# Moving the probabilities-times-v products ahead of the transposes in every slot of a fused attention and two-MLP kernel

**Trace summary.** The page is one execution under the profiler, slowest core; times in us unless marked ns, Lnnn a source line. Parts: engine busy times, 40 slices in busy tenths (PEclk is TensorE's granted clock), DMA queues, the critical chain, the costliest instruction groups (busy, mean ns, idle before and its releaser), DMA issues.

```text
span 1009.4 us, 17176 instructions
## 1 busy us (share of the span) xinstructions
PE 991.1 (98%) x6442; PEld 920.4 (91%) x6442; DVE 488.8 (48%) x1204; ACT 417.3 (41%) x1009; POOL 239.2 (24%) x326
## 2 busy tenths in 40 slices
PE   6999999999999999999999999999999999999998
PEld 3666799999999999999999999999999999999997
DVE  6778877667766776646567443112112112112211
ACT  4657666666655665543344542112112112112111
POOL 7655555444444444336000000000000000000000
PEclk9999999999999999999999999999999999999999
DMA  9333311111111220012013200100000000001001
GB/s 331 138 132 103 106 60 65 64 64 64 64 42 61 64 64 27 1 53 74 2 43 105 84 22 1 32 1 8 24 0 16 16 0 24 7 0 31 0 0 31
DMA packets 23817, 51.04 MB, mean 51 GB/s; under 512 B 2124, under 2 KB 11340, under 8 KB 23752
## 3 DMA queue, kind: packets, MB, share of 16 engines
q1 hardware_dynamic: 23752, 50.19, 15.0%
HBM read 45.30 MB, written 4.87 MB: 50 GB/s over the span
## 4 chain that ended last, share of the span: by engine, by line
PE 93%; DVE 3%; ACT 2%; issue 1%; DMA 0%; DVEq 0%; ACTq 0%
PE ps L615 30%; PE ps L548 20%; PE ps L625 15%; PE ps L563 9%; PE ps L527 4%; PE ps L487 4%; PE ps L473 4%; PE ps L513 4%; PE ps L465 2%; PE ps L503 2%; DVE pT L883 1%; DVE xs L920 1%; DVE probs L865 0%; DVE qb L845 0%; ACT probs L666 0%
## 5 line engine op out<-in xcount | busy, mean ns | idle before, releaser
L615 PE MATMUL ps<-xc,wtile 128*128 128x384 f32 x1728 | 311.1, 336 | 0.0
L615 PEld LDWEIGHTS ps<-xc,wtile 128*128 128x128 f32 x1728 | 301.6, 188 | 5.1
L548 PE MATMUL ps<-xs,wtile 128*128 128x256 f32 x1728 | 228.9, 285 | 2.2 <-DVE xs L920 1.4
L548 PEld LDWEIGHTS ps<-xs,wtile 128*128 128x128 f32 x1728 | 214.2, 190 | 4.2 <-issue 1.6
L1042 DVE TENSOR_TENSOR prod_c<-ps,prod_c 128x384 f32<-128x384 f32 x72 | 40.2, 558 | 293.3 <-PE ps L615 293.3
L625 PE MATMUL ps<-wod,uc 128*128 128x512 f32 x648 | 160.7, 393 | 0.0
L625 PEld LDWEIGHTS ps<-wod,uc 128*128 128x128 f32 x648 | 120.5, 188 | 23.6 <-DVE uc L1045 1.3
L393 POOL TENSOR_SCALAR probs<-probs,row_inv 128x128 f32<-128x128 f32 (+2 forms) x144 | 82.3, 584 | 205.6 <-DVE row_inv L875 205.5
L666 ACT ACTIVATE probs<-probs,row_min 128x128 f32<-128x128 f32 (+2 forms) x144 | 84.1, 585 | 86.5 <-DVE row_min L865 85.8
L563 PE MATMUL ps<-us,w 128*128 128x256 f32 x864 | 115.7, 283 | 1.2 <-DVE us L974 1.2
L563 PEld LDWEIGHTS ps<-us,w 128*128 128x128 f32 x864 | 107.7, 189 | 2.6 <-DVE us L974 1.6
(11 more groups left out here) (80 smaller groups left out, 1024.7 us busy)
## 6 DMA issues: line engine op xcount, KB each, us to landing
qk_raw<-qk SPq DMA_DIRECT2D x32, 608.0 KB, 3.8
w_raw<-w_gv SPq DMA_DIRECT2D x12, 512.0 KB, 3.3
v_raw<-v_l SPq DMA_DIRECT2D x16, 320.0 KB, 4.3
out<-act_T SPq DMA_DIRECT2D x18, 256.0 KB, 2.7
w3T<-w3t SPq DMA_DIRECT2D x8, 512.0 KB, 8.4
w_raw<-w SPq DMA_DIRECT2D x8, 512.0 KB, 4.5
wo_raw<-wo SPq DMA_DIRECT2D x12, 256.0 KB, 2.6
wout<-w_out SPq DMA_DIRECT2D x4, 512.0 KB, 6.2
```

What stands on the lines that cost most here:

```text
L548: mm = pe.matmul(ps[:, up_bank(n), j * CB:(j + 1) * CB], up_w(t, a, j, kt), xs[:, c % 2, b, kt, :], start=(kt == 0 and x == 0), stop=(kt = ...
L615: mm = pe.matmul(ps[:, slot + j, 0:CC], up_w(t, a, j, kt), xc[:, b, kt, :], start=(kt == 0 and x == 0), stop=(kt == KT - 1 and x == 2))
```

**Timings so far.**

| | before |
|---|---|
| median of 3 runs | 1012.06 us (1011.4 to 1014.33) |
| the profiled execution's own time | 1011.94 us |
| its span in the trace | 1009.4 us |
| TensorE (PE) busy | 991.1 us, 98% of the span |
| VectorE (DVE) busy | 488.8 us, 48% |
| ScalarE (ACT) busy | 417.3 us, 41% |
| GpSimd (POOL) busy | 239.2 us, 24% |
| TensorE in the chain that ended last | 93% of the span |

**Reference program.**

```python
scores = (q @ k.T) / sqrt(D) + cum[:, None] - cum[None, :]   # causal, else -1e9
attn   = exp(scores - max); attn = attn / (sum(attn) + 1e-9)
x      = (attn @ v)                  # heads laid side by side: 2304 x 512
x      = (((x @ w1) * (x @ w2)) @ w3) @ w_out          # first block, called B
y      = x / rms(x) * rms_g
out    = (silu(y @ w_gate) * (y @ w_val)) @ wo         # second block, called C
```

**Modification.** In the program of TensorE the call of `probs_v(s - 2)` moves from the end of slot s to a place between the early pieces and `probs_transpose(s - 1)`. The instructions, their number and their semaphores stay the same, and so do the programs of all other engines.

```diff
                 for m in early:
                     b_piece(m)
+                if s >= 2:
+                    probs_v(s - 2)
                 if 1 <= s <= GROUPS:
                     probs_transpose(s - 1)
                 for w in second:
                     w34_piece(w)
                 for m in late:
                     b_piece(m)
-                if s >= 2:
-                    probs_v(s - 2)
```

**After the run.** New time over old: 1.032, so slower.

| | before | after |
|---|---|---|
| median | 1012.16 us (4 runs, 1011.4 to 1014.33) | 1044.77 us (4 runs, 1044.21 to 1046.06) |
| ratio to before | | 1.032, 95% interval 1.0302 to 1.0339 |
| span of the profiled execution | 1009.4 us | 1042.0 us |
| TensorE busy | 991.1 us, 98% | 997.9 us, 96% |
| TensorE in the chain that ended last | 93% | 83% |

The account below looks back on a forecast made before the run. TensorE was taken to bound the kernel; waits of 1.5 and 0.8 us made 2.3 us a set, 26 us over 11.4 sets, lowered to 24 for VectorE catching up: 1036 us, between 1021 and 1050.

Parts of the forecast that it names:

- TensorE has no slack where the change acts, so new waits are added to the end: TensorE, 330 to 450 us: busy for all of 120.00 us, so nothing to win and any new wait lengthens the kernel.
- The wait for the transposed probabilities costs nothing new: The product's wait for `pT_lo` adds nothing, since the transposes that now follow it wait for the same count.
- The sum would be 0.4 us late in one slot and 0.8 in another of every five, and in the second the delay would not grow: From group 21 on, VectorE's output sum ends after the product's new place; 1.2 us a set, 14 us; second may not move.
- The delay of the first slot would grow to about 1.5 us: Late pieces and transposes about a microsecond later push back VectorE's q part, bias pass and sum: 0.4 becomes about 1.5 us.
- the early product costs by delaying all the probabilities' work, the sum being only where it shows: An experiment's rival: later transposes and late pieces cost the time, above 1035 us without the sum's wait; no chance given.
- the prediction's own way to the other side, 1008 us: Sum delayed little; normalisation gains a microsecond before the transposes, clearing waits of the first 23 slots; 0.03 for faster.
- Stalls let VectorE catch up: VectorE regains some time while the product stalls, so the loss was taken as 24 us instead of 26.
- The steady set: Five slots, of which two stall, lose 2.3 us; 11.4 such sets in slots 23 to 79 make 26 us.

**Why the prediction was right.**

The main cause is the wait for the sum of the output. From slot 23 on, the product with v may start only when VectorE has added up the output of the group before, because both use one PSUM bank. VectorE makes that sum in the same slot, behind its bias pass (bias and row minimum of the scores). At the slot's end it had long been done; in the middle of the slot it has not in two of five slots. The number that shows it: with the changed order of TensorE kept and only the copy and the sum taken a slot earlier, the kernel took 1016.94 us instead of 1044.77, so 27.8 of the 32.6 us were this wait and what it brought with it. The earlier sum was not tried with the old order, but it seems to win little by itself: nine sets of five slots averaged 27.55 us with it, 27.60 in the kernel before.

- **TensorE has no slack where the change acts, so new waits are added to the end: right.** It was busy for all of 120 us there before. A set of five slots grew by 2.24 us, the two gaps in its weight loads by 2.29, and the end moved with them.
- **The wait for the transposed probabilities costs nothing new: right, as far as the rows show.** The two large new waits of the trace after are both for the sum (15.3 and 10.4 us).
- **The sum would be 0.4 us late in one slot and 0.8 in another of every five, and in the second the delay would not grow: right.** In the second slot it ended 0.76 us too late, as the trace before had it, and the weights came 0.11 later still. VectorE's low part of q, the q part, which stands ahead of the bias pass, did start 0.40 us later there, but it ended 0.67 us after the GpSimd instruction beside it (0.68 before), and that had not moved in the slot.
- **The delay of the first slot would grow to about 1.5 us, because the late pieces (block B's work behind the transposes) now end later and VectorE reaches its q part and its bias pass through them: right.** The q part started 0.88 us later against the middle of the slot, and the gap in the weight loads became 1.42 us. In the last such slot, which has no q part, it was 0.39. The lateness itself is not what costs. With the sum taken a slot earlier the bias pass stayed as late, and the gap was gone. With the sum taken just ahead of the bias pass the gap fell to 0.33 us and the kernel took 1020.53 us.
- **A rival fell: that the early product costs by delaying all the probabilities' work, the sum being only where it shows.** It would have kept the time above 1035 us without the wait, and it would have cost about 12 us in slots 2 to 22, where the product waits for an older sum. The order changed in those slots alone cost 2.2 us (1014.64 against 1012.41). That also answers the prediction's own way to the other side, 1008 us, by which the earlier product would clear waits of the first slots: they grew.

The time lay in the range of 1021 to 1050 us, 8.8 us above the forecast of 1036. Three terms were mis-sized.

- **"Stalls let VectorE catch up", which took 2 us off: wrong.** The gaps were 1.24 and 0.69 us in the rows of the products in each set from about 200 us to 446 us, with no decline. The likely reason: when TensorE waits, VectorE's next bias pass waits for TensorE's next scores, so nothing is caught up.
- **The steady set was taken for all of slots 23 to 79.** The order changed from slot 31 on alone cost 20.5 us, near the 22 us that 9.8 sets of 2.24 make. But the eight slots ahead of that, 23 to 30, cost about 9.9 us (32.6 less 20.5 and less 2.2 for the first slots, if the parts add), where 1.6 steady sets would have been 3.6. Their four waits for the sum make 6.8 us; the longest was 2.65 us, in a slot whose early piece (block B's work ahead of the product) is empty, and the next, of 1.83 us, came in a slot where the low half of a weight tile (1.21 us) stood ahead of the sum on VectorE. Behind these two waits TensorE's granted clock fell to between 0.50 and 0.68 for about 4 us each, and the clock lost there and around the start of block B was 3.3 us more than before (5.06 against 1.72). The split of the 9.9 us between waits and clock was read from one trace and not tried by itself.
- **The 2.2 us of slots 2 to 22 were left out.** There the longest wait of the scores for the row minimum grew from 1.53 to 2.27 us, without any wait for the sum: the bias pass that makes the minimum stood behind a q part and the low half of a weight tile, and all three came later against TensorE's work. With the smaller waits of this kind the growth was 1.3 us (2.1 to 3.4); the rest of the 2.2 was not traced.

The earlier sum did not bring the time down to that of the kernel before. 4.5 us stayed by the medians, 2.2 of them those first slots. In its trace the delay is 3.4 us where block B starts and 3.3 where its last product with w1 and w2 does, so none of it arose between them. A wait of 2.25 us near 165 us, where the low half of a weight tile on VectorE (1.68 us) delays block B itself, was made good by shorter sets.

The Trainium skill, "Perfetto Trace Analysis", section "Optimization Strategy", says that a gap which keeps repeating on the engine that should be saturated can mean that there is not enough SBUF or PSUM for the next tile. The trace agrees in part: it has such a gap, 1.24 us in each steady set, with a single bank for the output, but the earlier sum removed it with that single bank. A second bank was not tried, since all eight are in use. The Trainium skill's "PSUM — Partial Sum Buffer", section "PSUM bank collisions raise a hardware error", states that two engines may not touch one bank of the same partitions at once, even at disjoint columns, by which half a bank would not serve as the second buffer; no run here shows that.

**What to carry to other kernels.**

Before an instruction is moved forward on a saturated engine, list every semaphore that it waits for, and read in the trace when each is raised against the new place, not the old one: the rows of two slots of the trace before, with a sum that ended 0.41 and 0.76 us after the new place, gave about half of the 2.24 us that a set of five slots lost. Then ask what stands ahead of that producer on its own engine and whether the move delays it further, which here turned 0.41 into a gap of 1.42 us and gave the other half. If the move is wanted all the same, move the producer too: putting the sum ahead of its neighbour on VectorE, with no work saved, took the kernel from 1044.77 to 1020.53 us.

**What the runs showed that was not expected.**

- The granted clock came down behind gaps of 2.65 and 1.83 us in the stream of products, and in the kernel before (0.60 and 0.55 from 118 to 122 us) behind one of 1.39 us at the start of block B. The length of the gap does not settle it: with the sum a slot earlier, gaps of 1.41 us at that place and of 2.25 us near 165 us left the clock at 1.00, as did gaps of 1.24 and 0.69 us in the changed kernel, repeated 10 times and 9 times.
- With the sum a slot earlier, most sets took less than in the kernel before, 27.45 against 27.60 us (27.55 on average, since some took 27.9). Rows of the kernel with the earlier sum:

```profile
322.96 1.24 PE L503 MATMUL ps<-pT,vv 128*128 128x128 f32 x10
350.41 1.24 PE L503 MATMUL ps<-pT,vv 128*128 128x128 f32 x10
377.86 1.24 PE L503 MATMUL ps<-pT,vv 128*128 128x128 f32 x10
```

So from slot 23 on the order is not bad by itself once nothing waits; whether the product ahead of the transposes or the earlier sum brings the 0.15 us was not tried.
